# Layer 2's gate: relu and square on ScalarE, then one maximum-minimum on VectorE

**Trace summary.** The page is one execution under the profiler, slowest core; times in us unless marked ns, Lnnn a source line. Parts: engine busy times, 40 slices in busy tenths (PEclk is TensorE's granted clock), DMA queues, the critical chain, the costliest instruction groups (busy, mean ns, idle before and its releaser), DMA issues.

```text
span 835.5 us, 13104 instructions
## 1 busy us (share of the span) xinstructions
PE 811.5 (97%) x5446; PEld 763.8 (91%) x5446; DVE 456.2 (55%) x794; ACT 296.9 (36%) x449; POOL 0.7 (0%) x6
## 2 busy tenths in 40 slices
PE   6899999999999999999998999999998999999998
PEld 5899999999999999999998998998996888888886
DVE  5787546526645554635766678677675222232232
ACT  4544322213312223212325455446554223222232
POOL 0000000000000000000000000000000000000000
PEclk8999999999999999999999999999999999999999
DMA  6642021012011103210220522424355343233342
GB/s 215 205 149 90 27 88 38 14 64 70 21 64 39 39 14 101 64 76 38 76 77 38 189 112 78 189 114 169 145 178 174 102 134 133 94 133 116 114 135 90
DMA packets 36187, 83.69 MB, mean 100 GB/s; under 512 B 3872, under 2 KB 5920, under 8 KB 36128
## 3 DMA queue, kind: packets, MB, share of 16 engines
q1 hardware_dynamic: 35696, 82.07, 28.8%
q10 hardware_dynamic: 432, 0.79, 0.2%
HBM read 54.53 MB, written 28.31 MB: 99 GB/s over the span
## 4 chain that ended last, share of the span: by engine, by line
PE 86%; DVE 7%; ACT 2%; issue 2%; DMA 2%; SPq 0%; ACTq 0%; DVEq 0%
PE ps L637 8%; PE ps L639 8%; PE ps L638 8%; PE ps L517 7%; PE ps L518 7%; PE ps L519 7%; PE ps L498 7%; PE ps L499 7%; PE ps L500 7%; PE ps L551 6%; PE ps L554 6%; PE ps L553 6%; PE ps L459 1%; PE ps L427 1%; DVE w_lo L977 1%
## 5 line engine op out<-in xcount | busy, mean ns | idle before, releaser
L727 ACT ACTIVATE gate_sb<-ps 128x384 f32<-128x384 f32 x96 | 47.2, 491 | 260.9 <-PE ps L500 250.3
L517 PE MATMUL ps<-g_hi,w_hi 128*128 128x384 f32 x384 | 130.4, 340 | 5.5 <-DVE g_lo L991 5.5
L518 PE MATMUL ps<-g_lo,w_hi 128*128 128x384 f32 x384 | 128.4, 334 | 0.0
L519 PE MATMUL ps<-g_hi,w_lo 128*128 128x384 f32 x384 | 128.3, 334 | 0.0
L498 PE MATMUL ps<-x_hi,w_hi 128*128 128x384 f32 x380 | 127.0, 334 | 0.0
L500 PE MATMUL ps<-x_hi,w_lo 128*128 128x384 f32 x380 | 127.0, 334 | 0.0
L499 PE MATMUL ps<-x_lo,w_hi 128*128 128x384 f32 x380 | 127.0, 334 | 0.0
L637 PE MATMUL ps<-w_hi,x_hi 128*128 128x512 f32 x288 | 112.8, 392 | 2.3 <-DVE x_lo L1073 2.3
L639 PE MATMUL ps<-w_hi,x_lo 128*128 128x512 f32 x288 | 112.8, 392 | 0.0
L638 PE MATMUL ps<-w_lo,x_hi 128*128 128x512 f32 x288 | 112.6, 391 | 0.0
L973 DVE CAST g_hi<-gate_sb 128x384 fp32r<-128x384 f32 x96 | 34.2, 356 | 92.1 <-PE ps L519 91.8
(11 more groups left out here) (122 smaller groups left out, 1204.5 us busy)
## 6 DMA issues: line engine op xcount, KB each, us to landing
g_scratch<-raw SPq DMA_DIRECT2D x32, 384.0 KB, 2.3
prob_pt<-g_scratch SPq DMA_DIRECT2D x24, 384.0 KB, 3.0
spare<-g_scratch SPq DMA_DIRECT2D x24, 384.0 KB, 3.0
raw<-w_in SPq DMA_DIRECT2D x24, 256.0 KB, 3.0
g_scratch<-y_sb SPq DMA_DIRECT2D x16, 384.0 KB, 2.4
scratch<-y_sb SPq DMA_DIRECT2D x6, 768.0 KB, 4.1
att_in<-q_blocks SPq DMA_DIRECT2D x16, 256.0 KB, 3.8
att_in<-v_blocks SPq DMA_DIRECT2D x16, 256.0 KB, 2.7
```

The source lines that it names most:

```text
L517: pe.matmul(bank, wh, gh, start=(s == 0), stop=False)
L518: pe.matmul(bank, wh, gl, start=False, stop=False)
L519: mm = pe.matmul(bank, wl, gh, start=False, stop=(s == CHUNKS - 1))
```

**Starting point.**

| what | before |
|---|---|
| time, median of 3 runs (lowest to highest) | 837.21 us (836.62 to 837.41) |
| profiled execution: its own time, its span | 837.27 us, 835.5 us |
| busy over the span: TensorE, VectorE, ScalarE | 811.5 (97%), 456.2 (55%), 296.9 (36%) us |
| the 24 groups | about 449 to 631 us |
| 540 to 600 us: TensorE, VectorE, ScalarE busy | 58.59, 45.05, 31.75 of 60.00 us |
| granted TensorE clock, 420 to 620 us | 1.00 |
| starts of p3 in the last groups, by the chain | 593.53, 601.02, 608.49, 615.96, 623.42 us |

**Reference program.**

```python
def _moe2_ref(x, w_in, w_out):
    h = x @ w_in
    beta = 1.0
    neg = h <= -beta
    pos = h >= beta
    g = np.where(pos, h, np.where(neg, 0.0, (h + beta) ** 2 / (4.0 * beta)))
    return (g @ w_out).astype(np.float32)
```

**Change tried.** Before, VectorE clips h to -1..1, ScalarE squares half of that plus a half, and VectorE takes the maximum of h and the square. After, ScalarE makes relu(0.5 h + 0.5) and squares it, and VectorE takes max(h, 1) and the minimum of that and the square. The two clips leave VectorE's program, and each relu stands where its square stood on ScalarE, right before it.

```diff
--- before.py
+++ after.py
@@ -776,14 +776,21 @@
 
             def square_of_p(n):
 
+                act.wait_ge(c21_done, n + 1)
+                if n >= 3:
+                    act.wait_ge(gp_out[n % 3], 16 * (n // 3))
+                act.activation(gp_sb[n % 3], ab_banks(n), ACT.Relu, bias=half[:, 0:1], scale=0.5).then_inc(clip_p, 1)
                 act.wait_ge(clip_p, n + 1)
-                act.activation(gp_sb[n % 3], gp_sb[n % 3], ACT.Square, bias=half[:, 0:1],
-                               scale=0.5).then_inc(square_p, 1)
+                act.activation(gp_sb[n % 3], gp_sb[n % 3], ACT.Square).then_inc(square_p, 1)
 
             def square_of_s(n):
 
+                act.wait_ge(c12_made, n + 1)
+                if n > 0:
+                    act.wait_ge(gate_s, n)
+                act.activation(sq_sb, gs_sb[n % 3], ACT.Relu, bias=half[:, 0:1], scale=0.5).then_inc(clip_s, 1)
                 act.wait_ge(clip_s, n + 1)
-                act.activation(sq_sb, sq_sb, ACT.Square, bias=half[:, 0:1], scale=0.5).then_inc(square_s, 1)
+                act.activation(sq_sb, sq_sb, ACT.Square).then_inc(square_s, 1)
 
             def round_w_out(p):
 
@@ -1039,27 +1046,17 @@
                 dve.wait_ge(c12_done, n + 1)
                 dve.tensor_tensor(gs_sb[n % 3][:, 0, :], d_bank(n), u2_sb[n % 2], ALU.add).then_inc(c12_made, 1)
 
-            def clip_of_p(n):
-
-                dve.wait_ge(c21_done, n + 1)
-                if n >= 3:
-                    dve.wait_ge(gp_out[n % 3], 16 * (n // 3))
-                dve.tensor_scalar(gp_sb[n % 3], ab_banks(n), -1.0, 1.0, ALU.max, ALU.min).then_inc(clip_p, 1)
-
             def gate_of_p(n):
 
                 dve.wait_ge(square_p, n + 1)
-                dve.tensor_tensor(gp_sb[n % 3], ab_banks(n), gp_sb[n % 3], ALU.max).then_inc(gate_p, 1)
-
-            def clip_of_s(n):
-
-                dve.wait_ge(c12_made, n + 1)
-                dve.tensor_scalar(sq_sb, gs_sb[n % 3], -1.0, 1.0, ALU.max, ALU.min).then_inc(clip_s, 1)
+                dve.scalar_tensor_tensor(gp_sb[n % 3], ab_banks(n), 1.0, gp_sb[n % 3],
+                                         ALU.max, ALU.min).then_inc(gate_p, 1)
 
             def gate_of_s(n):
 
                 dve.wait_ge(square_s, n + 1)
-                dve.tensor_tensor(gs_sb[n % 3], gs_sb[n % 3], sq_sb, ALU.max).then_inc(gate_s, 1)
+                dve.scalar_tensor_tensor(gs_sb[n % 3], gs_sb[n % 3], 1.0, sq_sb,
+                                         ALU.max, ALU.min).then_inc(gate_s, 1)
 
             def rest_of_w_out(p):
 
@@ -1089,12 +1086,10 @@
                 U, p = divmod(n, FPAIRS)
                 first, last = p == 0 and U > 0, p == FPAIRS - 1 and U + 1 < TWINS
                 if n > 0:
-                    clip_of_p(n - 1)
                     make_c12(n - 1)
                 if last:
                     rest_of_xx(U + 1, "B21")
                 if n > 0:
-                    clip_of_s(n - 1)
                     gate_of_p(n - 1)
                 if first:
                     rest_of_xx(U, "B22")
@@ -1197,9 +1192,7 @@
                 group(n)
             rest_of_g2(0)
             rest_of_g2(1)
-            clip_of_p(GROUPS - 1)
             make_c12(GROUPS - 1)
-            clip_of_s(GROUPS - 1)
             gate_of_p(GROUPS - 1)
             gate_of_s(GROUPS - 1)
             rest_of_w_out(FPAIRS - 2)
```

**Effect.** The kernel now needs 0.92% more time.

The changed kernel takes 845.2 us (median of 4 runs, 843.5 to 846.52), the kernel before 837.31 us on the same chip (4 runs, 836.62 to 838.48). The ratio is 1.0092, with a 95% interval of 1.007 to 1.0113: 7.9 us slower.

The account below looks back on a forecast made before the run. TensorE was taken to set the time in the 24 groups, through the loop that releases p3. Losses of 6.8, 5.7 and 0.3 less gains of 2.0 and 0.3 gave about +10.5 us: 847.5 us predicted, range 843 to 851.

Parts of the forecast that it names:

- the loop that releases the next p3: In the 24 groups: the relu of "s" enters this loop behind `copy_u2`, costing 0.94 us, about 0.95 with the handover.
- VectorE's savings are worth nothing by themselves: In the 24 groups: the two clips saved, 0.96 and 0.56 us a group, gain nothing, since VectorE has time to spare.
- The eight groups with `make_t`: Groups where `make_t` stands in the loop: about 0.1 us is spare, so each loses about 0.85 us, 6.8 us together.
- The six last groups: Groups with the 1.23 us subtraction in the loop: nothing is spare, so 6 times 0.95 is lost, 5.7 us.
- The plain groups: The plain groups have about 1 us spare and lose next to nothing, at most 0.5 us in all; 0.3 in the sum.
- The borders: Two borders between tile pairs: the relu starts about 1 us sooner than the queued clip, giving back about 2 us.
- The tail: The tail of the kernel: perhaps 0.3 us given back.
- The strongest way to the other side: Relus of "s" cost much less or overlap the wait for `copy_u2`, so only borders count: 835 us; faster given 0.04.

**Why the prediction was right.**

**The main cause.** (p1 to p7 are the seven half-size products of a group, "p" and "s" the two pairs of its results. TensorE awaits `copy_u2` before p7, `copy_u3` before p4 and `make_c22` before p3.) The relu of "s" was put on ScalarE behind `copy_u2`, into the loop that releases the next p3 (p6, `copy_u2`, relu, square, gate, `make_t` or the rest of the output weights, `make_c22`). Moved ahead of `copy_u2`, with the same work on every engine, the kernel took 834.27 us in place of 845.2: that place costs 10.9 us, more than the whole loss of 7.9.

**VectorE's savings are worth nothing by themselves: right, outside of the borders.** VectorE lost 35.3 us of work, and in the loop's groups it only idled longer in front of the gate of "s" (2.9 us in place of 1.4). The clip of "s" that left had run while `copy_u2` was still awaited.

**Why the relu could not run early.** In a late group of the changed kernel its operand was complete at 616.92 us (`make_c12`, 616.36 and 0.56) and ScalarE idle from 616.81, but the relu started at 618.81, behind `copy_u2`, which waited for p6 until 618.44. ScalarE runs its program in order. The Trainium skill, page "TensorE: Matmul & The Clock Gate", section "Architectural detail: the array is 16× 32×32, not 1× 128×128", says that ScalarE and VectorE are strictly first in, first out; the trace agrees, with 1.6 us of idle ScalarE in front of that `copy_u2`.

**The eight groups with `make_t`: right.** (Starts are those of matmuls in the timelines; a plain group takes 7.28 us from start to start.) The forecast was 6.8 us, at 0.85 a group, from a relu of about 0.95 us and 0.1 us to spare. From start to start TensorE's matmuls take 6.64 us longer over these groups: about 1.05 us in the first of each four, and 0.75 in the others, where the step from one `make_c22` to the next grew from 7.28 to 8.03 us. With `make_t` moved behind `make_c22` the kernel took 838.9 us, 6.3 us less than 845.2, and the step went back to 7.28.

**The six last groups: right, a bit too dear.** Forecast 5.7 us, at 0.95 a group; measured 5.28 by TensorE's starts, 0.88 a group, with a step of 8.35 in place of 7.47 us. What was missed is the square: it lost its bias operand and took 0.85 us in place of 0.94. The loop grew by the 0.98 us from the relu's start to the square's, less 0.09: 0.89 us, next to the 0.88 measured. In the `make_t` groups 0.13 us of that was spare. The Trainium skill, page "ScalarE: Activation LUTs", section "What ACT_TABLE_LOAD costs", has such a term: each per-partition pointer operand adds about 93 ns; the trace agrees (940 against 847 ns for the two squares of 768 elements).

Also missed is a second wait in these groups. `copy_u3` stands behind relu, square and the rounding of the output weights on ScalarE, and p4 awaits it: p4 starts 0.64 us late for it, and p3, right behind p4, a further 0.31 us late for `make_c22`. The loop that was forecast ends last and sets the loss; but an earlier `make_c22` alone would give back, by an estimate from these two numbers, only about 0.3 of the 0.88 us. No run takes the two apart.

**The plain groups: nothing.** For the groups with neither `make_t` nor the rest of the output weights the forecast was 0.3 us, at most 0.5; TensorE's matmuls there take 57.20 us in both kernels.

**The borders: right, too small.** Where one tile pair follows another, the forecast was a gain of 2.0 us, from a relu that no longer queues behind VectorE's other work; measured 3.60 by TensorE's starts. This is the term that was sized worst. The forecast went by four waits of 0.6 to 0.7 us in front of matmul rows, 2.6 us together, while the matmuls at the borders took 4.77 us more than at the pace of the plain groups before, and 1.17 after. The cause was right: at the first border the clip of "p" had started 1.2 us after the last matmul of p4 ended (501.39 to 502.61 us), the relu starts 0.2 us after it (504.89 to 505.10). With the gate of "p" changed alone the borders gained 3.58 us and the kernel took 832.81 us against 837.45 of before. With the gate of "s" changed alone they gained 0.12, and it took 849.54 us. So the change is a gain and a loss glued together.

**The tail: not seen.** Forecast 0.3 us of gain; from the last `make_c22` to the end it is 205.31 us before and 205.25 after. TensorE's clock fell in this stretch in both profiles (granted 0.61 from 640 to 644 us before, 0.75 from 649.26 to 653.26 after), so a few tenths cannot be told here.

**The sum.** 6.8 + 5.7 + 0.3 - 2.0 - 0.3 = +10.5 us was forecast; TensorE's starts show 6.64 + 5.28 + 0 - 3.60 = +8.32, and the medians +7.9. Most of the difference of 2.2 us is the borders (1.6). The time fell 2.3 us under the likeliest value of 847.5 us, inside the range of 843 to 851, with each of the two large losses near its forecast, so not by errors that cancel. The strongest way to the other side, a relu that overlaps the wait for `copy_u2`, did not occur here, but it is what the moved relu shows: 834.27 us, where 835 had been named.

**What to carry to other kernels.**

When work moves from one spare engine to another, look at where it stands in that engine's order. Here the relu cost nothing in the loop's groups when it stood ahead of the copy that waits (and 1.1 us at the borders, where that copy was late); behind it, it was paid in full wherever the loop had no slack. Find the loop that releases the bottleneck engine, add up its steps per kind of group, and compare with that engine's own step (7.28 us here): the same 0.88 us cost nothing in plain groups, mostly 0.75 with `make_t`, and all 0.88 in the last six. When you take a loss apart by stage, measure the bottleneck engine's own starts: those of `make_c22`, which can shift within its slack, put the gain at the borders at 2.93 in place of 3.60 us. Test the two halves of a change apart; here one half alone is 4.6 us faster than before.

**What had not been expected of the hardware.**

The same square is 0.09 us shorter without scale and bias operand (847 against 940 ns, 24 of each gate).

After the same wait of 2.39 us ahead of the groups, TensorE's clock stayed at its upper level in one execution and fell to the lower in another. The stretch from 446 to 450 us, busy time of TensorE, its weight loads, VectorE, ScalarE and GpSimd with their counts, then granted clock, DMA share and GB/s; first the kernel before:

```profile
446.00:450.00 4.00, 4.00 (x22) 3.83 (x23) 4.00 (x4) 2.36 (x3) 0.00 (x0) 1.00 0.00 0
```

and the changed kernel:

```profile
446.00:450.00 4.00, 4.00 (x16) 4.00 (x15) 3.95 (x4) 1.35 (x3) 0.00 (x0) 0.57 0.00 0
```

The granted 0.57 is a mean close to the lower level (1.2 of 2.4 GHz): 16 matmuls in place of 22. The end of that wait came at 445.47 us in the changed kernel and at 445.97 before, yet the first `make_c22` came 0.95 us later: 1.45 us went to the clock, in a part that the change does not touch. The kernels with the relu moved, with the gate of "p" alone changed and with `make_t` later show the same fall there (0.64, 0.61 and 0.64); that with the gate of "s" alone changed shows 1.00. The kernel before has such a fall later, after the wait of 2.27 us at 638.52 (0.61 from 640 to 644 us), and so has the gate of "s" alone (0.50 from 652.68 to 656.68), where the moved relu and the gate of "p" alone have 1.00. So the early fall goes with the changed gate of "p" in all six profiles, but there is one profile of each kernel: whether the change brings it about, and how, stays open. A difference of 1 to 2 us between two executions here can be that alone.
